# Clustered attention with two feed-forward stages: the head pipeline's start and its score tiles rearranged, with matmuls of zeros on TensorE

## The diff under test

- Rows of head 1 are loaded right behind those of head 0, into the space of the first weights (`raw1`), with a semaphore of their own; its similarities go into bank 4.
- PE runs both similarities, both one-hot turns and all six score tiles of head 0 ahead of the first unit, and also score tile 0 of head 1. Around them stand 8, 4 and 4 bfloat16 matmuls of 128 by 128 by 512, of the matrix `ident_b` with zeros, into banks that are not in use (`idle_rows`). `zeros` is set earlier for this.
- The k half of the cluster rows of head 0 is made by ACT instead of DVE.
- In every head the score tiles of the next one stand behind units 1, 3, 5 and 6 (before: 0, 2, 4 and 6), and the first two of the next but one behind units 8 and 10 (before: 9 and 11). The similarity stands behind unit 3 (before: 1). On DVE the row maximum of tile 0 stands ahead of the head result, that of tile 1 ahead of `rows`, and the similarities stand behind the row maximum of tile 3.

The declarations of semaphores are left out of the diff.

```diff
--- before.py
+++ after.py
@@ -341,7 +342,7 @@
         prep = {}
-        for use in ("sim 0", "turn 0", "max 0", "sim 1", "turn 1", "sim 2", "turn 2", "max 1"):
+        for use in ("sim 0", "turn 0", "turn 1", "max 0", "sim 2", "turn 2", "max 1"):
             prep[use] = len(prep)
@@ -363,6 +364,12 @@
             return 0 if m else (0, 2, 5)[i % 3]
+        def raw_rows(m):
+
+            if m == 1:
+                return tuple(raw1[:, x].rearrange("p c f -> p (c f)")[:, 0:S] for x in range(2))
+            return raw_q[:], raw_k[:]
+
         def own(n):
@@ -413,9 +420,10 @@
             def load_rows(n):
-                for dst, src in ((raw_q, q_h), (raw_k, k_h)):
+                for dst, src in zip(raw_rows(n), (q_h, k_h)):
                     for half in range(2):
-                        sp.dma_start(dst[half * D:(half + 1) * D], src[n]).then_inc(qk_in, DMA)
+                        sp.dma_start(dst[half * D:(half + 1) * D], src[n])\
+                            .then_inc(qk_first_in if n == 1 else qk_in, DMA)
             def load_values(n):
@@ -423,9 +431,10 @@
             sp.dma_start(cen[:], centroids.rearrange("h c d -> (h c) d")).then_inc(cen_in, DMA)
             load_rows(0)
+            load_rows(1)
             load_values(0)
             sp.wait_ge(rows_lo, 2)
-            load_rows(1)
+            load_rows(2)
             load_values(1)
@@ -441,9 +450,8 @@
             def zero_rows(count):
                 return zeros[:].rearrange("p (a n) -> p a n", a=1).broadcast_to((P, count, DM))
-            for m in (2, 3):
-                sp.wait_ge(rows_lo, 2 * m)
-                load_rows(m)
+            sp.wait_ge(rows_lo, 6)
+            load_rows(3)
             sp.wait_ge(zeros_set, 1)
@@ -553,6 +561,7 @@
             nc.gpsimd.affine_select(out=ident_b[:], in_=ident_b[:], compare_op=ALU.not_equal, fill=1.0, base=0,
                                     pattern=[[-1, P]], channel_multiplier=1).then_inc(consts_pool, 1)
+            nc.gpsimd.memset(zeros[:], 0.0).then_inc(zeros_set, 1)
             nc.gpsimd.iota(iota_i[:, 0:C], pattern=[[1, C]], base=-C, channel_multiplier=0)\
@@ -571,7 +580,6 @@
                 chain.link(nc.gpsimd.memset(vx[:, n, :, other(n)], 1.0))
             chain.link(nc.gpsimd.memset(probs[:, :, HALF:], 1.0))
-            nc.gpsimd.memset(zeros[:], 0.0).then_inc(zeros_set, 1)
             chain.link(nc.gpsimd.memset(ones_b[:], 1.0))
@@ -708,15 +716,16 @@
             def similarity(m):
-                pe.wait_ge(prep_free, prep[f"sim {m}"])
+                if m != 1:
+                    pe.wait_ge(prep_free, prep[f"sim {m}"])
                 for w, rows in enumerate((qb, kb)):
...
                     for j in range(J):
                         at = (w * J + j) * 2 * C
-                        last = mm(psum[:, 7, at:at + 2 * C], rows[:, m % SLOTS, j * P:(j + 1) * P],
+                        last = mm(psum[:, 4 if m == 1 else 7, at:at + 2 * C], rows[:, m % SLOTS, j * P:(j + 1) * P],
                                   cen_r[:].rearrange("p b h t c -> p (b h t c)")[:, m * 2 * C:(m + 1) * 2 * C],
                                   start=True, stop=True)
-                last.then_inc(prep_ready, 1)
+                last.then_inc(sim_first if m == 1 else prep_ready, 1)
             def turn_onehot(m):
@@ -781,53 +790,66 @@
                     turned(n + 1, u + 2 - UNITS, n + 2 if u + 2 == UNITS else None)
+            def idle_rows(count, at):
+
+                for _ in range(count):
+                    mm(bank(at), ident_b[:], zeros[:].bitcast(BF16)[:, 0:CT], start=True, stop=True)
+
             def first_head():
+                pe.wait_ge(zeros_set, 1)
+                idle_rows(8, 4)
+                similarity(0)
+                similarity(1)
+                turn_onehot(0)
+                idle_rows(4, 5)
+                for i in range(5):
+                    scores(0, i)
+                turn_onehot(1)
+                scores(0, 5)
+                idle_rows(4, 4)
+                turn_max(0, "max 0", J)
+                scores(1, 0)
+                turned(0, 0, 1)
+                turned(0, 1)
                 for u in range(UNITS):
                     ahead(0, u)
                     values(0, u)
-                    if u == 1:
-                        similarity(1)
+                    if u == 0:
+                        scores(1, 1)
+                    elif u == 1:
+                        similarity(2)
+                        scores(1, 2)
                     elif u == 3:
-                        turn_onehot(1)
-                    elif 5 <= u < 9:
-                        scores(1, u - 5)
-                    if u == 5:
-                        similarity(2)
+                        scores(1, 3)
+                    elif u == 5:
+                        scores(1, 4)
+                        turn_onehot(2)
+                    elif u == 6:
+                        scores(1, 5)
                     elif u == 8:
-                        turn_onehot(2)
+                        turn_max(1, "max 1", J)
                     elif u == 9:
-                        scores(1, 4)
-                        scores(1, 5)
-                        turn_max(1, "max 1", J)
-                    elif u >= 10:
-                        scores(2, u - 10)
+                        scores(2, 0)
+                    elif u == 11:
+                        scores(2, 1)
             def head(n):
...
                     ahead(n, u)
                     values(n, u)
-                    if n + 1 < HEADS:
-                        if u in (0, 2, 4, 6):
-                            scores(n + 1, 2 + u // 2)
-                        elif u == 8:
-                            turn_max(n + 1, f"max {n + 1}", J)
-                    if n + 2 < HEADS:
-                        if u == 1:
-                            similarity(n + 2)
-                        elif u == 6:
-                            turn_onehot(n + 2)
-                        elif u in (9, 11):
-                            scores(n + 2, (u - 9) // 2)
-
-            similarity(0)
-            turn_onehot(0)
-            for i in range(J):
-                scores(0, i)
-            turn_max(0, "max 0", J)
-            turned(0, 0, 1)
-            turned(0, 1)
+                    if u == 6 and n + 2 < HEADS:
+                        turn_onehot(n + 2)
+                    if u in (1, 3, 5, 6) and n + 1 < HEADS:
+                        scores(n + 1, 2 + (1, 3, 5, 6).index(u))
+                    elif u == 8 and n + 1 < HEADS:
+                        turn_max(n + 1, f"max {n + 1}", J)
+                    if u == 3 and n + 2 < HEADS:
+                        similarity(n + 2)
+                    elif u in (8, 10) and n + 2 < HEADS:
+                        scores(n + 2, (u - 8) // 2)
+
             first_head()
@@ -1019,6 +1041,7 @@
             act.wait_ge(cen_sum, 1)
             copy(cen_s[:, 1:2], cen_s[:, 0:1], ACT.Sqrt).then_inc(cen_root, 1)
+            nc.scalar.preload_act_table_set(EXP_AND_LN)
             act.wait_ge(cen_tr, 1)
@@ -1026,12 +1049,16 @@
             def rows(m, w):
-                act.wait_ge(qk_in, (m + 1) * (4 * DMA))
+                raw_q, raw_k = raw_rows(m)
+                if m == 1:
+                    act.wait_ge(qk_first_in, 4 * DMA)
+                else:
+                    act.wait_ge(qk_in, max(m, 1) * (4 * DMA))
                 if m >= SLOTS:
...
                 s = m % SLOTS
                 if w == 0:
-                    copy(qa[:, s], raw_q[:], ACT.Copy).then_inc(rows_hi, 1)
+                    copy(qa[:, s], raw_q, ACT.Copy).then_inc(rows_hi, 1)
                 else:
@@ -1039,11 +1066,6 @@
                 act.wait_ge(prep_ready, prep[f"turn {m}"] + 1)
                 q_rows, k_rows = (psum[r:r + PAD, 7, 0:HALF].bitcast(BF16) for r in ROW0)
-                if m == 0:
-                    copy(qa[D:TOP, 0], q_rows, ACT.Copy).then_inc(first_rows, 1)
-                    act.wait_ge(first_rows, 2)
-                    act.sem_inc(prep_free, 1)
-                    return
                 copy(qa[D:TOP, m % SLOTS], q_rows, ACT.Copy)
@@ -1106,15 +1128,20 @@
             def first_head():
+                rows(0, 0)
+                rows(0, 1)
+                rows(1, 0)
+                rows(1, 1)
+                rows(2, 0)
+                cluster_rows(0)
+                rows(2, 1)
+                cluster_rows(1)
+                exps(0, 0)
                 for u in range(UNITS):
                     next_exps(0, u)
-                    if u == 4:
-                        cluster_rows(1)
-                    elif u in (5, 6):
-                        rows(2, u - 5)
+                    if u == 6:
+                        reciprocals(0, 0)
                     elif u == 7:
-                        reciprocals(0, 0)
-                    elif u == 9:
                         cluster_rows(2)
@@ -1125,8 +1152,8 @@
                     if u == 0:
```

(71 more changed lines are left out.)

## The computation

```python
q_assign = np.argmax(np.einsum('bhsd,hcd->bhsc', q_n, c_n), axis=-1)   # rows and centroids of norm 1
k_assign = np.argmax(np.einsum('bhsd,hcd->bhsc', k_n, c_n), axis=-1)
mask = q_assign[:, :, :, None] == k_assign[:, :, None, :]
scores = np.where(mask, scale * np.matmul(q, k.transpose(0, 1, 3, 2)), -1e9)
scores = scores - np.max(scores, axis=-1, keepdims=True)
attn = np.exp(scores)
attn = attn / (np.sum(attn, axis=-1, keepdims=True) + 1e-09)
x = np.matmul(attn, v)                    # to 1536 tokens of 512 numbers
h = x @ w_in                              # 512 to 2048
x = (h * (1.0 / (1.0 + np.exp(-1.702 * h)))) @ w_out
# then 8 experts (512 to 1024 to 512, ReLU), the best two of each token by noisy logits, weighted and added
```

## Where the time went without the edit

| what | value |
|---|---|
| time, median of 3 (lowest, highest) | 973.36 us (973.28, 974.22) |
| the profiled execution: its time, its span | 974.71 us, 973.0 us |
| busy share: PE, DVE, ACT, POOL | 93%, 54%, 43%, 14% |
| PE busy from 0 to 60 us; from 100 to 200 us | 32.0 us of 60; 96.6 us of 100 |
| granted clock of PE over the span | 0.975 |
| chain that ended last: PE, DVE | 79%, 15% |

### Its profile

The page is one execution under the profiler, slowest core; times in us unless marked ns, Lnnn a source line. Parts: engine busy times, 40 slices in busy tenths (PEclk is TensorE's granted clock), DMA queues, the critical chain, the costliest instruction groups (busy, mean ns, idle before and its releaser), DMA issues.

```text
span 973.0 us, 12424 instructions
## 1 busy us (share of the span) xinstructions
PE 908.8 (93%) x4299; PEld 733.0 (75%) x4299; DVE 528.2 (54%) x950; ACT 421.9 (43%) x684; POOL 136.5 (14%) x144
## 2 busy tenths in 40 slices
PE   3889999999999999999999995599999999999995
PEld 2666777667676888888888884488888888888884
DVE  6468878778775543446443644244353444435373
ACT  2457676776767422434234322224343442434320
POOL 2012112212211100000400131400000000004062
PEclk9999999999999999999999997599999999999998
DMA  3213314314216333232532351435342634527364
GB/s 86 66 41 92 116 42 114 95 49 118 84 57 221 130 109 107 87 130 88 173 127 89 119 173 70 148 138 178 107 162 86 205 114 150 179 95 250 127 217 155
DMA packets 84301, 118.98 MB, mean 122 GB/s; under 512 B 19258, under 2 KB 47930, under 8 KB 84256
## 3 DMA queue, kind: packets, MB, share of 16 engines
q1 hardware_dynamic: 79328, 104.08, 33.2%
q0 software_dynamic: 4928, 14.35, 4.2%
HBM read 89.12 MB, written 29.39 MB: 122 GB/s over the span
## 4 chain that ended last, share of the span: by engine, by line
PE 79%; DVE 15%; issue 2%; DMA 1%; ACT 1%; POOL 0%; SPq 0%; POOLq 0%; DVEq 0%; ACTq 0%
PE psum L845 10%; PE psum L846 10%; PE psum L847 10%; PE psum L859 9%; PE psum L860 9%; PE psum L861 9%; PE psum L774 6%; DVE neg_max L1345 5%; PE psum L759 2%; PE psum L990 2%; PE psum L739 2%; PE psum L760 2%; DVE qa L1352 1%; PE psum L857 1%; PE psum L856 1%
## 5 line engine op out<-in xcount | busy, mean ns | idle before, releaser
L774 PE MATMUL psum<-probs,vx 128*128 128x386 f32 x384 | 158.7, 495 | 0.3 <-ACT probs L1056 0.3
L859 PE MATMUL psum<-down_hi,hid_hi 128*128 128x512 f32 x384 | 151.3, 394 | 0.0
L861 PE MATMUL psum<-down_hi,hid_lo 128*128 128x512 f32 x384 | 149.8, 390 | 0.0
L860 PE MATMUL psum<-down_lo,hid_hi 128*128 128x512 f32 x384 | 149.8, 390 | 0.0
L1056 ACT ACTIVATE probs<-psum 128x384 f32<-128x384 f32 x192 | 91.9, 491 | 89.4 <-PE psum L760 86.4
L1223 ACT ACTIVATE hid_hi<-psum 128x448 fp32r<-128x448 f32 x64 | 35.0, 547 | 185.5 <-PE psum L847 179.6
L1345 DVE TENSOR_REDUCE neg_max<-psum 128x1 f32<-128x768 f32 x96 | 90.9, 952 | 29.8 <-PE psum L739 29.5
L1629 DVE SCALAR_TENSOR_TENSOR hid_lo<-psum,hid_hi 128x384 fp32r<-128x384 f32 x64 | 35.6, 557 | 124.2 <-ACT hid_hi L1223 113.6
L1197 ACT ACTIVATE gelu<-psum 128x512 f32<-128x512 f32 x48 | 28.7, 599 | 158.8 <-PE psum L847 151.1
L845 PE MATMUL psum<-sx_hi,up_hi 128*128 128x448 f32 x256 | 94.7, 370 | 0.0
L846 PE MATMUL psum<-sx_lo,up_hi 128*128 128x448 f32 x256 | 94.4, 369 | 0.0
(11 more groups left out here) (189 smaller groups left out, 1500.5 us busy)
## 6 DMA issues: line engine op xcount, KB each, us to landing
raw<-in_moe_w SPq DMA_DIRECT2D x64, 512.0 KB
raw<-in_moe_w_in SPq DMA_DIRECT2D x24, 512.0 KB
raw<-in_moe_w_out SPq DMA_DIRECT2D x24, 512.0 KB
slot_x<-zeros SPq DMA_DIRECT2D x7, 1024.0 KB, 5.4
raw_q<-in_q SPq DMA_DIRECT2D x32, 192.0 KB, 3.3
raw_k<-in_k SPq DMA_DIRECT2D x32, 192.0 KB, 3.6
slot_rows<-slot_x SPq DMA_DIRECT2D x8, 768.0 KB
slot_y<-y_sb SPq DMA_DIRECT2D x7, 768.0 KB, 3.8
```

Of the source, the lines that this page charges most:

```text
L774: mm(psum[:, 5 + half, 0:WIDE], vx[:, n % 2, c], probs[:, at % SLOTS], start=(c == 0), stop=(c == J - 1)).then_inc(unit_done, 1)
L859: mm(dst, hid_hi[:, f % 2, cols], down_hi[:, slot, f % GP], start=(f == 0), stop=False)
L860: mm(dst, hid_hi[:, f % 2, cols], down_lo[:, slot, f % GP], start=False, stop=False)
L861: return mm(dst, hid_lo[:, f % 2, cols], down_hi[:, slot, f % GP], start=False, stop=(f == pieces - 1))
```

## Expected

PE was taken to set the pace in the attention stage. Terms +2 - 12.8 - 4 - 5 gave about -20 us, cut to -18 for slow clock and DVE waits: 955.5 us, range 950 to 962.

## On the chip

Change in run time: -2.9%.

The changed kernel takes 946.29 us (median of 4, 945.47 to 947.12) against 973.38 us before: a ratio of 0.9714, 95% interval 0.9703 to 0.9726, or 27.1 us less. The forecast was 18 us less, 955.5 in a range of 950 to 962, so the change gives half as much again. In the profiled executions PE is busy for 50.7 of the first 60 us, against 38.0 of 60 before; the table of the time before has 32.0 there, which is not what its trace shows.

A forecast was written before the change was run, and what follows sets the result against it.

The forecast's parts named there:

- The first transposed tile 2 us later: Start of first head: its cluster rows, both on ACT behind the third head's q rows, delay score tile 0: +2 us.
- The first head about 17 instead of 29.8 us, -12.8: First head's transposed tiles to the second's: with preparation moved ahead, it should run like a later head: -12.8 us.
- 4.2 us that the second head loses in recovering: From 54.42 to 161.90, six heads need 107.5 us against 103.3; nearly all the excess should go: -4 us.
- 5 us in the steady heads: Steady heads: of 6.8 us PE waits, in 26 pieces, for the row maximum freeing the score banks, about 5 go.
- The reason of the steady gain: Steady heads: maxima ahead of the head result on DVE and spread tiles remove about 5 us of PE waits.
- 2 us taken off for slow clock and DVE waits in the first head: First head: it may still see some slow clock and DVE waits, so the gain of about 20 becomes 18 us.
- The rival: 14 steady heads: PE starved, for instance 1.5 us at unit 8 by ACT's cluster rows; +21 against -17, some 977 us; slower 0.05.
- The feed-forward stages only shift: Feed-forward stages: bound by PE, so they only shift in time.

## Afterwards

### Why the prediction was wrong

The direction and the place were right; the size was not, 18 us less against 27.1. The main cause of the measured outcome is two gains of nearly the same size: the preparation of the second head no longer lies in the middle of the first one's units (13.8 us up to the third head's turned maxima), and in the steady heads PE stands still far less for the one pair of score banks (13.7 us from there to the dense stage). Nearly the whole error lies in the second. With the new order of the steady heads alone the kernel took 959.42 us, with the new start alone also 959.42, by their ratios 14.5 and 13.6 us less for the order and the start, and the two ratios multiply to that of the whole change.

- **The first transposed tile 2 us later.** It came at 27.61 instead of 24.58, 3.0 us later. One reason was named, ACT making both halves of the cluster rows behind the third head's q rows: those wait for their load until 16.08, and the cluster rows end at 18.56. That step was about right: with the new start alone, zeros included, the tile came at 26.73, and without the zeros at 26.70, both 2.1 us later. The other 0.9 us belong to the one execution: its load landed 0.4 us later, and the last group of zeros held the turning of the maxima by 0.5 us.
- **The first head about 17 instead of 29.8 us, -12.8.** It took 15.4 us (27.61 to 43.04), -14.4. Right in kind, a little small.
- **4.2 us that the second head loses in recovering.** The figure was what six heads took beyond 6 x 17.22 us, and 17.22 was read from one head only. The heads alternate: the turned maxima of the kernel before stand at 142.35, 160.43 and 177.63 us, 18.08 and 17.20 apart, and the mean is 17.64. Six heads of that are 105.8 us of the 107.5, so only 1.7 us was recovery. In the sum up to the third head's turned maxima the errors cancel by luck: 2 - 12.8 - 4 = -14.8 forecast, -13.8 measured.
- **5 us in the steady heads.** This is the step that failed: they gave 13.7. The prediction took the idle time ahead of the score tiles, 6.8 us in 26 pieces, for all that PE lost there. But a pair of values matmuls counts as busy for 0.81 us while its successor can start after 0.35 us, so each stall hides its first 0.46 us in the busy time. By start times PE lost 22.4 us to score tiles from 62 to 299 us. Halving the row maximum on DVE, from 0.95 to 0.56 us, with all orders left as they were, gave 13.9 us by the ratio (959.92 us), and the same pairs lost 7.1 us instead of 22.4, so the loss was indeed that wait.
- **The reason of the steady gain**, maxima ahead of the head result on DVE and tiles spread on PE, was right, but the prediction did not see that the two are one. With DVE's order alone the kernel took 0.24% longer (976.45 against 974.41 us), with PE's alone 0.73% longer (981.33). DVE's alone delays the k rows that the similarity wants behind unit 1 (5.6 us of new waits); PE's alone asks for the score tile at unit 10 while DVE still works at the head result (18.4 us of waits for the maximum instead of 6.8). With both, and a small move on ACT, the kernel took 959.42 us.
- **2 us taken off for slow clock and DVE waits in the first head.** Not needed: behind its first transposed tile the matmuls of 384 columns stood 0.18 us apart, and the head took 15.4 us.
- **The rival**, PE starved in each steady head by the cluster rows on ACT at unit 8, did not come: waits for score tiles are 0.3 us in all. A starving of the feared size did come, at another tile, when PE's order stood alone: there the score tile started 2.10 us behind the values matmul instead of 0.35, in the head looked at.
- **The feed-forward stages only shift.** Right: 27.5 us at their start (316.80 against 289.31), 27.1 at the end.

The prediction did not price the 16 matmuls of zeros. Without them the kernel took 946.84 us against 946.29, ratios 0.9718 and 0.9714 with intervals that overlap. In both profiles that have them the first units ran at the higher clock, and the first head took 1.6 us less than without (15.4 against 17.0). What of that reaches the end is too small for the times to show.

The busy share of PE had hidden the stalls: 97% from 62 to 294 us before, while a head could be 1.1 us shorter. The Trainium skill, page "Perfetto Trace Analysis", in its opening says that matmul busy time is a bad metric for the distance to the limit because matmuls are pipelined. This trace agrees, with 22.4 us lost and 6.8 recorded as waits.

What stays open: the small move of `pair_hi` on ACT (behind units 1 and 4 instead of 2 and 4) was only run together with the rest, so it is not shown that the orders of PE and DVE alone make the pair. No run split the new start into its early load and its order.

### What to carry to other kernels

Measure stalls of PE from start to start, against the same pair of instructions where nothing is waited for; the idle time in the page can be far less than what was lost (6.8 against 22.4 us here). Take the length of a repeating stage over many rounds, since neighbouring rounds can differ. When one engine's order is moved around a shared buffer, move that of the engine that frees it as well: either alone can be worse than none.

### What the runs showed of the hardware

- **The granted clock of the records can miss a slow stretch.** The kernel before, 25 to 30 us, and two matmuls of 384 columns within it:

```profile
25.00:30.00 5.00, 5.00 (x14) 3.77 (x13) 1.57 (x2) 1.97 (x4) 0.00 (x0) 1.00 0.41 111
```

```profile
25.70 0.52 PE L760 MATMUL psum<-qb,kb 128*128 128x384 f32 x1
26.02 0.52 PE L759 MATMUL psum<-qa,ka 102*128 102x384 f32 x1
```

  The record says 1.00, 2.4 GHz. The two start 0.32 us apart, as 384 columns would at 1.2 GHz; at 28.06 and 28.25 in the changed kernel they are 0.19 apart. PE had been idle for most of 21.5 to 24.58 us. The kernel without zeros has the same 0.32 us and a record of 1.00 in this stretch. The Trainium skill, page "TensorE: Matmul & The Clock Gate", section "Seeing it yourself", warns that the clock events of a trace have been observed to be unreliable on trn2. This trace agrees.

- **An instruction of DVE took twice as long beside one of POOL.** In the kernel before, the comparison of the similarities with their maximum on DVE takes 0.36 us at 171.60, in a head without the subtraction on POOL, and 0.78 us at 154.34, while POOL subtracts from 153.89 to 154.89:

```profile
154.34 0.78 DVE L1327 TENSOR_TENSOR hit<-sim,best 128x192 f32<-128x192 f32 x1
```

```profile
153.89 1.00 POOL L591 TENSOR_TENSOR xt_lo<-head_x,xt_hi 128x384 fp32r<-128x384 f32 x1 [2.50 <-ACT xt_hi L1076]
```

  This subtraction runs in every second head, and it is those heads that took 18.08 instead of 17.20 us; that one makes the other was not tried. In the changed kernel the subtraction still runs and the heads take 16.6 and 16.4 us, so what is left of the difference is 0.2 us. The Trainium skill, page "SBUF — State Buffer", section "SBUF: two separate sides", says that a DVE instruction with two SBUF inputs and a GpSimd instruction that reads SBUF exclude each other for the whole instruction. The stretched instruction here has two such inputs and agrees; no run isolates it.
